# Opening of an attention-and-MLP kernel: token sums of v made by accumulating DMAs, and another order of the first attention half

## The diff under test

The sum of v over four tokens is formed differently. Tokens 0 and 2 of each four are loaded, one into `vd` and the other into `v_late`; GpSimd then issues eight DMAs that add token 1 onto `vd` and token 3 onto `v_late`, and one GpSimd addition for each half adds the two. TensorE makes the pooled scores ahead of block 1's scores and the pooled outputs ahead of the turning of blocks 0 and 1; the pooled part is written first into the "first" tiles and the block outputs are accumulated onto it. ScalarE takes the exps of the pooled part ahead of those of blocks 1 and 2, and VectorE takes over the copies of the turned pooled probabilities. Banks and idle transposes are set anew.

```diff
--- before.py
+++ after.py
@@ -84,15 +84,15 @@
 
     FIRSTS = [("first", c) for c in range(KC)]
     opening = [(kind, c) for c in range(KC) for kind in ("qT", "kT")] + [("kE",)]
-    opening += pair("S", 0) + [("kP",)] + pair("S", 1) + pair("ps", 0) + pair("ps", 1) + pair("S", 2) + pair("P", 0)
-    opening += pair("pt", 0) + pair("pt", 1) + [("po", 0), ("po", 1)] + pair("P", 1) + [("block", 0), ("add", 0, 1), ("add", 1, 1)]
-    opening += [("block", 1)] + pair("P", 2) + [("add", 2, 2), ("add", 3, 2), ("block", 2)]
+    opening += pair("S", 0) + [("kP",)] + pair("ps", 0) + pair("ps", 1) + pair("S", 1) + [("mask", 2)] + pair("pt", 0) + pair("pt", 1)
+    opening += pair("S", 2) + [("po", 0), ("po", 1)] + pair("P", 0) + pair("P", 1) + [("add", c) for c in range(KC)]
+    opening += [("block", 0), ("block", 1)] + pair("P", 2) + [("block", 2)]
     BANK_OF = {("kE",): 4, ("kP",): 5, ("po", 0): 2, ("po", 1): 3}
-    for kind, pairs in {"S": (6, 0, 6), "P": (0, 0, 0), "ps": (2, 4), "pt": (2, 4)}.items():
+    for kind, pairs in {"S": (6, 0, 6), "P": (4, 2, 6), "ps": (2, 4), "pt": (2, 4)}.items():
         for n, bk in enumerate(pairs):
             BANK_OF.update({(kind, n, e): bk + e for e in range(2)})
     for c, bk in enumerate((4, 6, 0, 2)):
-        BANK_OF.update({("qT", c): bk, ("kT", c): bk + 1, ("first", c): 4 + c})
+        BANK_OF.update({("qT", c): bk, ("kT", c): bk + 1, ("first", c): (0, 1, 4, 5)[c]})
     for c in range(KC):
         BANK_OF.update({("qF", c): c % 2, ("kF", c): c % 2})
     for a in (2, 3):
@@ -102,8 +102,8 @@
         BANK_OF[("out", i)] = i % 2
         BANK_OF.update({(kind, i, e): e for kind in ("S", "P") for e in range(2)})
 
-    IDLE = {("qT", 0): 20, ("qT", 2): 6, ("kT", 2): 6, ("S", 0, 0): 6, ("S", 2, 0): 3, ("P", 0, 0): 7, ("pt", 0, 0): 3,
-            ("pt", 1, 0): 3, ("po", 0): 12, ("P", 1, 0): 2}
+    IDLE = {("qT", 0): 20, ("qT", 2): 6, ("kT", 2): 6, ("S", 0, 0): 6, ("pt", 0, 0): 3, ("pt", 1, 0): 2, ("po", 0): 3, ("P", 1, 0): 3,
+            ("P", 2, 0): 2}
 
     heads = []
     for c in range(KC):
@@ -144,7 +144,7 @@
             put(HEADS_AT[b], later, b, tasks)
         for t, place in enumerate(X_AT[b]):
             put(place, 0, b, X[t:t + 1])
-    SEQ = [(0, t) for t in opening if t[0] not in ("block", "add")] + [(0, t) for t in FIRSTS]
+    SEQ = [(0, t) for t in opening if t[0] not in ("mask", "block", "add")] + [(0, t) for t in FIRSTS]
     SEQ += [bt for key in sorted(PLAN) for bt in PLAN[key]]
 
 
@@ -225,7 +225,7 @@
             SUM0.append(SUM1[-1])
 
         c0 = ExitStack()
-        v_tok = sb("v_tok", [SB, 2, NH, POOL, D], f32, c0)
+        v_late = sb("v_late", [SB, 2, POOL, NH, D], f32, c0)
         v_blk = sb("v_blk", [KR, BL, NH, D], f32, c0)
         c0.close()
 
@@ -398,10 +398,10 @@
         k_read = sem("k_read")
         zeroed, consts = sem("zeroed"), sem("consts")
         pooled_qk, pooled_v, vd_stored, vd_loaded = sem("pooled_qk"), sem("pooled_v"), sem("vd_stored"), sem("vd_loaded")
-        v_tok_loaded = [sem("v_tok_loaded0"), sem("v_tok_loaded1")]
+        v_even_loaded = [sem("v_even_loaded0"), sem("v_even_loaded1")]
+        v_odd_added = [sem("v_odd_added0"), sem("v_odd_added1")]
         od_scaled, od_stored, od_loaded = sem("od_scaled"), sem("od_stored"), sem("od_loaded")
         ident_made, unseen_made, spread_made = sem("ident_made"), sem("unseen_made"), sem("spread_made")
-        od_first_made = sem("od_first_made")
         vd_made, unseen_copied, probs_made, outputs_made = sem("vd_made"), sem("unseen_copied"), sem("probs_made"), sem("outputs_made")
         att_full = [sem(f"att_full{n}") for n in range(len(ATT))]
         att_free = [sem(f"att_free{n}") for n in range(len(ATT))]
@@ -547,6 +547,12 @@
             return 16 * sum(len(out_moves(m)) for m in range(n % 2, n + 1, 2))
 
 
+        def v_tokens(n, t):
+            return v[0][:, HT * n:HT * (n + 1), :].rearrange("h (p t) d -> t p h d", t=POOL)[t]
+
+        def v_sum(n, t):
+            return v_late[:, n, 0] if t >= 2 else vd[:, n, :, :D]
+
         def first_tokens(x, n):
             return x[0][KC * n:KC * (n + 1), :HT, :].rearrange("h (p t) d -> t p h d", t=TRI)
 
@@ -653,13 +659,13 @@
                 for t in range(TRI):
                     sp.dma_start(first_half(0)[:, t, KC * n:KC * (n + 1)], first_tokens(q, n)[t]).then_inc(first_loaded[0][n], 16)
 
-            def load_v_tok(n):
-                sp.dma_start(view(v_tok[:, n], "p h t d -> p h (t d)"),
-                             v[0][:, HT * n:HT * (n + 1), :].rearrange("h (p t) d -> p h (t d)", t=POOL)).then_inc(v_tok_loaded[n], 16)
+            def load_v_even(n):
+                for t in (0, 2):
+                    sp.dma_start(v_sum(n, t), v_tokens(n, t)).then_inc(v_even_loaded[n], 16)
 
             load_second(1, k)
             for n in range(2):
-                load_v_tok(n)
+                load_v_even(n)
             sp.wait_ge(zeroed, 1)
             for i in range(BL):
                 lo = QR * i - POOL
@@ -885,9 +891,9 @@
                 full(last, ("kP",))
 
 
-            def block_scores(i):
+            def block_masks(i):
                 ps = [bank(task) for task in pair("S", i)]
-                half, at = i // BL, QR * (i % BL)
+                half = i // BL
                 if i == 0:
                     pe.wait_ge(unseen_copied, 2)
                 elif i == BL:
@@ -897,6 +903,12 @@
                 for e in range(2):
                     mm(view(ps[e][:QR, :KC * KR], "p (c k) -> p c k", c=KC), ones_r,
                        mask_r[:, which].unsqueeze(1).broadcast_to([QR, KC, KR]), start=True, stop=False)
+
+            def block_scores(i):
+                if i != BL - 1:
+                    block_masks(i)
+                ps = [PS[:, ATT[bank_of(0, task)]] for task in pair("S", i)]
+                half, at = i // BL, QR * (i % BL)
                 if i % BL == 0:
                     for c in range(KC):
                         for kind in (("qT", "kT"), ("qF", "kF"))[half]:
@@ -943,7 +955,7 @@
 
             def pooled_outputs(a):
                 ps = bank(("po", a))
-                pe.wait_ge(vd_made, 6)
+                pe.wait_ge(vd_made, 2)
                 for e in range(2):
                     read(pe, 0, ("pt", a, e))
                 for n in range(KC):
@@ -955,29 +967,26 @@
 
 
             def block_outputs(i):
+                ps = [PS[:, ATT[bank_of(0, task)]] for task in FIRSTS]
                 if i == 0:
-                    ps = [bank(task) for task in FIRSTS]
                     pe.wait_ge(v_blk_loaded, 16 * BL)
-                else:
-                    ps = [PS[:, ATT[bank_of(0, task)]] for task in FIRSTS]
                 for e in range(2):
                     read(pe, 0, ("P", i, e))
                 for c in range(KC):
                     for e in range(2):
                         last = mm(ps[c][64 * e:64 * e + 64, QR * i:QR * (i + 1)], v_blk[:, i, 2 * c + e], probsT(i, e, c)[:KR],
-                                  start=i == 0, stop=i == BL - 1)
+                                  start=False, stop=i == BL - 1)
                     if i == BL - 1:
                         full(last, FIRSTS[c])
                 if i < BL - 1:
                     last.then_inc(outputs_made, 1)
 
-            def add_pooled(c, blocks):
+            def add_pooled(c):
+                ps = bank(FIRSTS[c])
+                read(pe, 0, ("po", c // 2))
                 if c == 0:
-                    pe.wait_ge(od_first_made, 1)
                     pe.wait_ge(spread_made, 3)
-
-                for tokens in (slice(0, QR * blocks), slice(QR * blocks, HT)):
-                    mm(PS[:, ATT[bank_of(0, ("first", c))], tokens], od_first[:, P * c:P * (c + 1)], spread[:, tokens], start=False, stop=False)
+                mm(ps[:, :HT], od_first[:, P * c:P * (c + 1)], spread, start=True, stop=False)
 
 
             def block_out(i):
@@ -1161,6 +1170,8 @@
                     features(kind == "kT", *at)
                 elif kind == "kE":
                     features_behind()
+                elif kind == "mask":
+                    block_masks(*at)
                 elif kind == "kP":
                     pooled_k_features()
                 elif kind in ("S", "ps") and at[1] == 0:
@@ -1391,10 +1402,6 @@
                     act.wait_ge(outputs_made, 1)
                 free(A(all_probsT(i, e), view(ps[:KR, :KC * QR], "p (c q) -> p c q", c=KC), ACT.Copy), ("P", i, e))
 
-            def pooled_turned(a, e):
-                ps = bank(("pt", a, e))
-                free(A(pooled_probsT(a, e), ps[:SB, :2 * SD], ACT.Copy), ("pt", a, e))
-
             def second_x(i):
                 ps = bank(("out", i))
                 A(xs(1, HI, QR * (i - BL), QR * (i - BL + 1)), view(ps[:, :KC * QR], "p (c q) -> p c q", c=KC), ACT.Copy).then_inc(second_hi, 1)
@@ -1427,17 +1434,14 @@
             for c in range(KC):
                 q_features("qT", c)
             scale_sums(0)
```

(35 more changed lines are left out.)

## The computation

```python
def _attn_ref(q, k, v):                      # q, k, v: (4, 8, 576, 64) float32
    B, H, S, D = q.shape
    factor = 4
    Sd = S // factor
    scale = 1.0 / np.sqrt(D)
    def sm_attn(qq, kk, vv): ...             # softmax(scale * qq kk^T) vv
    q_d = q.reshape(B, H, Sd, factor, D).mean(axis=3)
    k_d = k.reshape(B, H, Sd, factor, D).mean(axis=3)
    v_d = v.reshape(B, H, Sd, factor, D).mean(axis=3)
    out_up = np.repeat(sm_attn(q_d, k_d, v_d), factor, axis=2)
    pos = np.arange(S)
    mask = np.abs(pos[:, None] - pos[None, :]) < factor
    scores = np.where(mask, scale * np.matmul(q, k.transpose(0, 1, 3, 2)), -1e9)
    attn = ...                               # softmax of scores, row by row
    return out_up + np.matmul(attn, v)

def _moe_ref(x, w_in, w_out):                # x: (2304, 512), w_in: (512, 2048)
    r = np.maximum(x @ w_in, 0.0)
    return (r * r) @ w_out

def _moe2_ref(x, w1, w2, w3, w_out):         # w1, w2, w3: (512, 768)
    return np.maximum(np.maximum(x @ w1, x @ w2), x @ w3) @ w_out
```

## Baseline

| | us |
|---|---|
| median of 3 runs | 784.49 |
| lowest, highest | 782.12, 785.59 |
| the profiled execution, its own time | 784.75 |
| its span in the profile | 783.0 |
| PE busy | 768.9 (98%) |
| DVE busy | 552.9 (71%) |
| ACT busy | 356.2 (45%) |
| POOL busy | 276.5 (35%) |

### Profiler output for the unedited kernel

How to read it: one execution, slowest core, us unless ns; L and a number is a source line. 1 busy time by engine, 2 the same in 40 slices (tenths; PEclk the granted TensorE clock), 3 DMA queues, 4 the chain that set the end, 5 groups by cost and what they waited for, 6 DMA issues and landing times.

```text
span 783.0 us, 14024 instructions
## 1 busy us (share of the span) xinstructions
PE 768.9 (98%) x5553; PEld 742.1 (95%) x5553; DVE 552.9 (71%) x703; ACT 356.2 (45%) x965; POOL 276.5 (35%) x248
## 2 busy tenths in 40 slices
PE   8999999999999999999999999999999999999997
PEld 7899999999999999899999999999999999899996
DVE  4667989999989799979880158656676564854562
ACT  4777674554754546654453567451123110511103
POOL 6666923448822448523362322444000000000000
PEclk9999999999999999999999999999999999999999
DMA  8991420142300325102000223240022000220002
GB/s 169 284 284 48 105 61 2 31 101 52 96 16 16 102 46 131 32 1 62 1 31 1 81 85 90 74 137 1 2 81 81 1 1 21 81 61 2 1 1 80
DMA packets 53256, 49.95 MB, mean 64 GB/s; under 512 B 23520, under 2 KB 44800, under 8 KB 52424
## 3 DMA queue, kind: packets, MB, share of 16 engines
q1 hardware_dynamic: 50756, 48.47, 23.1%
q10 hardware_dynamic: 2436, 0.60, 0.4%
HBM read 37.70 MB, written 11.21 MB: 62 GB/s over the span
## 4 chain that ended last, share of the span: by engine, by line
PE 91%; ACT 3%; DMA 2%; DVE 1%; POOL 1%; issue 1%; SPq 0%; ACTq 0%; DVEq 0%
PE PS L786 28%; PE PS L788 27%; PE PS L787 27%; PE PS L1033 2%; PE PS L828 2%; DMA out<-late 1%; PE PS L811 1%; PE PS L819 1%; ACT qkT L1259 1%; PE PS L835 1%; DMA WOr<-q 1%; PE PS L909 1%; PE PS L918 1%; PE PS L952 1%; POOL XS L2138 1%
## 5 line engine op out<-in xcount | busy, mean ns | idle before, releaser
L2203 POOL TENSOR_TENSOR G<-g,G 128x288 fp32r<-128x288 f32 x128 | 143.2, 1120 | 224.1 <-ACT G L1303 223.9
L786 PE MATMUL PS<-G,WO 128*128 128x288 f32 x512 | 155.1, 303 | 0.6 <-ACT x2s L1310 0.3
L787 PE MATMUL PS<-G,WO 128*128 128x288 f32 x512 | 151.2, 295 | 0.0
L788 PE MATMUL PS<-G,WO 128*128 128x288 f32 x512 | 150.8, 295 | 0.0
L786 PE MATMUL PS<-XS,WI 128*128 128x288 f32 x480 | 146.1, 304 | 0.0
L787 PE MATMUL PS<-XS,WI 128*128 128x288 f32 x480 | 141.9, 296 | 0.0
L788 PE MATMUL PS<-XS,WI 128*128 128x288 f32 x480 | 141.8, 295 | 0.0
L1298 ACT ACTIVATE PS<-PS 128x288 f32<-128x288 f32 x128 | 50.9, 398 | 129.0 <-PE PS L788 114.2
L786 PEld LDWEIGHTS PS<-G,WO 128*128 128x128 f32 x512 | 96.4, 188 | 2.4 <-POOL G L2203 1.0
L787 PEld LDWEIGHTS PS<-G,WO 128*128 128x128 f32 x512 | 97.1, 190 | 0.0
L788 PEld LDWEIGHTS PS<-G,WO 128*128 128x128 f32 x512 | 96.8, 189 | 0.0
(11 more groups left out here) (236 smaller groups left out, 1578.6 us busy)
## 6 DMA issues: line engine op xcount, KB each, us to landing
x_scratch<-x2s SPq DMA_DIRECT2D x8, 576.0 KB, 5.6
late<-x_scratch SPq DMA_DIRECT2D x12, 384.0 KB, 4.1
out<-late SPq DMA_DIRECT2D x15, 256.0 KB
qk<-q SPq DMA_DIRECT2D x6, 576.0 KB, 5.5
qk<-k SPq DMA_DIRECT2D x3, 1152.0 KB, 9.1
vb<-v SPq DMA_DIRECT2D x3, 1152.0 KB, 7.5
WOr<-moe_w_out SPq DMA_DIRECT2D x6, 512.0 KB, 7.1
WIr<-moe_w SPq DMA_DIRECT2D x19, 128.0 KB, 2.3
```

Source lines behind the costliest of these rows:

```text
L786: mm(dst, wt(HI), xt_(HI), start=first, stop=False, skip_group_check=onto)
L787: mm(dst, wt(HI), xt_(LO), start=False, stop=False, skip_group_check=onto)
L788: return mm(dst, wt(LO), xt_(HI), start=False, stop=last, skip_group_check=onto)
L2203: Q.tensor_tensor(G[:, s % NGR, LO], g32[:, s % 2], G[:, s % NGR, HI].bitcast(f32), ALU.subtract).then_inc(g_ready, 1)
```

## On the chip

| | before | after |
|---|---|---|
| median, us | 784.35 | 823.93 |
| lowest to highest, us | 782.12 to 785.59 | 817.22 to 824.66 |
| profiled execution: own time, span, us | 784.75, 783.0 | 823.28, 821.5 |
| mean granted clock of TensorE | 0.996 | 0.966 |

The account below looks back on a forecast made before the run. The prediction took one path in the opening, through v's sums and TensorE's work behind them, as the bound. No gain in the sums and +1.5 us of TensorE work, partly hidden, gave +0.8 us: 785.3 us, 781.3 to 789.5 us 8 times in 10.

Parts of the forecast that it names:

- the time of the sums: Opening, GpSimd: last accumulating transfer issued near 19 us, landed near 23, v summed near 24.2 us; no gain against today.
- its own bound for the slower side: GpSimd transfers in the opening: over 1.2 us for each issue gives 788.5 us or more; slower by over 0.5%: 0.22.
- the sum: Whole kernel: +1.5 us from TensorE's longer work behind v's sums, partly hidden by later weight loads, leaving +0.8 us.
- scores and exps drawn forward: Opening, blocks 1 and 2: their scores and exps leave the path, which helps only if v's sums come earlier.
- TensorE's line: Opening, behind v's sums: pooled outputs, turns, additions, copy and block outputs make 10.3 us, 1.5 more than before.

## Review

### Why the prediction was wrong

**The main cause.** The kernel went from 784.35 to 823.93 us because the four-token sums of v were ready at 55.72 us and not at 24.14 us. GpSimd issued eight accumulating transfers of 72 KB, and each issue had to wait until the transfer before it had landed: 28.0 us of waits between the issues, beside 1.2 us for each issue. With the sums made as before, by three GpSimd additions for each half of the tokens, and all else of the change kept, the kernel took 792.2 us; that alone took back 31.7 of 39.6 us. With 28 idle transposes of TensorE besides, which keep its clock up while it waits for the sums, it took 784.87 us, and nothing of the loss was left that can be measured.

**Why each issue waited.** The kernel reserves 1024 bytes of a partition for the descriptors of GpSimd's transfers. Three changed kernels, each run once and profiled, show that it is their room that runs out. With 1600 bytes the first two issues followed each other without a wait; with two heads to a transfer instead of four they went in pairs; with one head to a transfer, and the same eight issues, five went in a row, seven waits became one of 4.7 us, and the sums were ready at 33.2 us. How the room is counted was not measured, but the packets of the queue give an estimate: for each of the 16 DMA engines a transfer of four heads has 25 packets, one of two heads 13 and one of one head 6 (3200, 3328 and 768 packets in all). At 32 bytes for a packet (28.5 to 32 would fit the runs) these are 800, 416 and 192 bytes, so that 1024 bytes hold one, two and five of them and 1600 bytes hold two of the largest, as the four traces have it. Room for two is not enough, however: with 1600 bytes the first transfer had landed at 21.2 us, the third issue came at 25.25 us, behind the landing of the second, the third and the fourth went alone, and the sums were ready at 55.5 us. When room comes free again stays open. The Trainium skill, page "DMA: Bandwidth & Descriptors", sections "Terms" and "SWDGE vs HWDGE vs iDMA", says that a descriptor has 16 bytes, that GpSimd writes them to rings in SBUF, and that one operation takes a pair, one for the read and one for the write. By that page of the Trainium skill 1024 bytes would be 64 places, an estimate. The traces agree with two descriptors of that size for each packet, 32 bytes; whether these are the pair is not shown.

**The other loads made the waits longer.** Beside the loads of the weights, of q and of v a transfer landed 4.3 to 8.8 us after its issue, and 3.1 to 3.3 us once they were done. The four waits beside them sum to 21.0 us; at the 2.3 us of the quiet ones they would be 9.2. So some 11.8 us of the delay lie there, an estimate. This is read from the trace of the changed kernel and was not tried by itself. The same page of the Trainium skill, section "Anatomy of one DMA — SWDGE (gpsimd) path", has a fit of about 2.0 us plus the bytes at 436 GB/s, which gives 2.2 us for 72 KB, an estimate; the trace has 3.1 us at the least, 1.2 of them the issue, and the measurement decides.

**The step that failed: the time of the sums.** The prediction took 0.5 us for an issue, from the queue of another engine, let the eight follow each other, and had the last issued near 19 us and landed near 23. The last was issued at 51.14 us. Two things were wrong: an issue on GpSimd took 1.2 us (its own bound for the slower side, 788.5 us or more, held that much), and the eight did not overlap, which neither the sum nor the bound had. The sum had 0 us for a later end of v's sums, and it measured 31.6 us. The latency from another queue had also been taken with transfers in flight together, and it was used as if that held here too.

**The second step that failed: the clock was not in the sum.** The prediction priced TensorE's work behind the sums at the clock of before and had no wait ahead of it. TensorE waited 35 us, its granted clock fell from 1.0 to 0.5, which is 1.2 instead of 2.4 GHz, and stayed there until about 79 us, over more than 20 us of work. From the first pooled output to the last block output the changed kernel took 18.2 us (55.76 to 73.91), and with the old sums and TensorE kept at work in the wait 10.4 us at full clock: 7.8 us for the clock. With 250 instead of 3 idle transposes in the changed kernel, which ended 8.2 us too early, the stretch took 13.5 us and the kernel 818.12 us; as single executions of the changed kernel ranged from 817.22 to 824.66 us, this time alone does not prove a gain. With 300 the kernel took 822.35 us, which stays open.

**What held.** That v's sums are what the opening hangs on, and that scores and exps drawn forward gain nothing as long as the sums come no earlier. TensorE's line from the first pooled output to the last block output was forecast at 10.3 us against 8.8 before and measured 10.4, in the kernel with the old sums and 28 idle transposes. The forecast counted 0.8 us of it in the time; that is too small to be seen: with the old sums and a busy TensorE the ratio was 1.0015 (0.9988 to 1.0041).

**The account.** The last block output ended at 73.91 us instead of 32.99, 40.9 us later: 31.6 for the sums, 7.8 for the clock and the rest, 1.5, for the order. The profiled span grew by 38.5 us, so some 2.4 us came back later; where was not traced.

### What to carry to other kernels

Before work is moved from an engine's additions to accumulating DMAs of GpSimd, look at the room reserved for their descriptors: where it holds one transfer, each issue waits for a landing, and here a transfer of 72 KB took 3.5 us from issue to issue in the quiet and up to 9 us beside other loads, while one GpSimd addition of twice as much data took 1.2 us. Price an issue by the queue that will make it, not by another one. And when an order draws work ahead of a wait, ask what TensorE does in the wait: with v's sums as before the clock fell behind a wait of 2.7 us, the kernel was 1.3% slower, and 28 idle transposes took it back.

### What the runs showed of the hardware

- An issue of GpSimd took 1.17 to 1.34 us for a transfer of 72 partitions by four heads, a pair of issues of two heads took about 2.3 us, and an issue of one head 0.86 us at the least: halving a transfer does not halve its issue.
- With 1024 bytes for descriptors each issue of a four-head transfer began 0.2 to 0.4 us after the landing of the transfer before it.
- TensorE's granted clock fell to 0.5 after an idle stretch from about 22.4 to 25.1 us (v's sums as before, new order), behind another of 1.3 us, and with 250 transposes in the changed kernel it fell again in the 8.2 us without work behind them.
- With 1024 bytes for descriptors two transfers of two heads or five of one head were issued in a row without a wait, and with 1600 bytes two of four heads.
- At the lower clock the 32 matmuls of the pooled outputs took 4.11 us instead of 2.26 us.
